# Key-by-value products per head, in 64-column tiles of the array

## What was changed

The sums of a half chunk's two pairs are formed after all of its outputs, and each pair's sum by two products, one for each head: 48 weight columns and 48 columns of values, with the result on partitions 0 to 47 or 64 to 111. Before, one product of 112 weight columns and 96 columns of values made both blocks and the two across. The blocks across are no longer written; VectorE clears the bank once at the start, and the first half chunk waits for that.

```diff
+                nc.vector.memset(ps_yu[0:ROWS, 1, 0:C], 0.0).then_inc(sums_zero, 1)
...
-                for u in range(2):
-                    hp = 2 * par + u
+                for hp in (2 * par, 2 * par + 1):
                     if c:
                         nc.tensor.matmul(y[:, pair_cols(hp)], fkq[:, n % RING, 2, hp, :], state[:, hp, :],
                                          start=True, stop=False)
                     for r in range(2):
                         cols = slice((2 * hp + r) * D, (2 * hp + r + 1) * D)
-                        mm = nc.tensor.matmul(y[:, cols], scores[:, par, r, u, :], v[:, n % RING, cols],
+                        mm = nc.tensor.matmul(y[:, cols], scores[:, par, r, hp % 2, :], v[:, n % RING, cols],
                                               start=c == 0, stop=c == 0 or r == 1)
-                    if c < NC - 1:
-                        mm = nc.tensor.matmul(ps_yu[0:ROWS, 1, pair_cols(hp)], kd_rows[:, par, u, :],
-                                              v[:, n % RING, pair_cols(hp)], start=True, stop=True)
+                if c < NC - 1:
+                    if g == 0:
+                        pe.wait_ge(sums_zero, 1)
+                    for hp in (2 * par, 2 * par + 1):
+                        for r in range(2):
+                            cols, rows = slice((2 * hp + r) * D, (2 * hp + r + 1) * D), slice(64 * r, 64 * r + D)
+                            mm = nc.tensor.matmul(ps_yu[rows, 1, cols], kd_rows[:, par, hp % 2, rows],
+                                                  v[:, n % RING, cols], start=True, stop=True)
                 mm.then_inc(y_done, 1)
```

More of the change, by code:

```diff
@@ L109, in attention_and_first_mlp @@
         y_done, state_added, state_done = attn_sem("y_done"), attn_sem("state_added"), attn_sem("state_done")
-        x_rows = attn_sem("x_rows")
+        x_rows, sums_zero = attn_sem("x_rows"), attn_sem("sums_zero")
         max_done, max_turned = attn_sem("max_done"), attn_sem("max_turned")
```

## The computation

```python
def _attn_ref(q, k, v, f_logit):
    B, H, S, D = q.shape                      # 4, 8, 768, 48
    f = 1.0 / (1.0 + np.exp(-f_logit))
    state = np.zeros((B, H, D, D), dtype=np.float32)
    y = np.zeros_like(q)
    for t in range(S):
        state = f[:, :, t, :, None] * state + np.einsum('bhd,bhe->bhde', k[:, :, t], v[:, :, t])
        y[:, :, t] = np.einsum('bhd,bhde->bhe', q[:, :, t], state)
    return y.astype(np.float32)

def _moe_ref(x, U, V, w_ch1, w_ch2):
    u = x + (x.transpose(0, 2, 1) @ U @ V).transpose(0, 2, 1)
    return u + np.maximum(u @ w_ch1, 0.0) @ w_ch2
```

## Where the time went without the edit

| | |
|---|---|
| median of 3 runs (lowest to highest) | 770.33 us (769.53 to 774.32) |
| profiled execution, its own time | 766.8 us |
| its span | 764.9 us |
| TensorE busy (matmuls) | 729.7 us, 95% |
| TensorE weight loads | 699.0 us, 91% |
| VectorE busy | 409.3 us, 54% |
| ScalarE busy | 238.4 us, 31% |
| GpSimd busy | 121.6 us, 16% |
| mean granted TensorE clock | 0.965 |

### Its profile

The page is one execution under the profiler, slowest core; times in us unless marked ns, Lnnn a source line. Parts: engine busy times, 40 slices in busy tenths (PEclk is TensorE's granted clock), DMA queues, the critical chain, the costliest instruction groups (busy, mean ns, idle before and its releaser), DMA issues. The chain is left out here.

```text
span 764.9 us, 11360 instructions
## 1 busy us (share of the span) xinstructions
PE 729.7 (95%) x4537; PEld 699.0 (91%) x4537; DVE 409.3 (54%) x761; ACT 238.4 (31%) x456; POOL 121.6 (16%) x138
## 2 busy tenths in 40 slices
PE   8768999999999999999999999989999999999992
PEld 7757899999999998999998999979999999998992
DVE  7964784655664655753633323256654655556251
ACT  5443552332531422431311312146114114204110
POOL 2122650000010000100000010234012103203000
PEclk9966799999999999999999899999999999999996
DMA  6539110212211113110000120070030030010001
GB/s 175 167 110 278 47 46 27 78 47 70 79 47 40 63 47 96 51 60 24 32 1 32 63 83 31 1 276 3 1 123 2 1 101 24 1 50 13 1 21 48
DMA packets 28238, 47.04 MB, mean 62 GB/s; under 512 B 3024, under 2 KB 17360, under 8 KB 28176
## 3 DMA queue, kind: packets, MB, share of 16 engines
q1 hardware_dynamic: 24976, 41.50, 17.2%
q10 hardware_dynamic: 3200, 4.72, 1.7%
HBM read 36.77 MB, written 9.44 MB: 60 GB/s over the span
## 5 line engine op out<-in xcount | busy, mean ns | idle before, releaser
L43 PE MATMUL ps_m<-uT_h,w_h 128*128 128x384 f32 x288 | 100.3, 348 | 0.0
L43 PE MATMUL ps_m<-hid_h,w_h 128*128 128x384 f32 x288 | 99.0, 344 | 0.0
L45 PE MATMUL ps_m<-uT_h,w_l 128*128 128x384 f32 x288 | 97.4, 338 | 0.0
L44 PE MATMUL ps_m<-uT_l,w_h 128*128 128x384 f32 x288 | 97.4, 338 | 0.0
L45 PE MATMUL ps_m<-hid_h,w_l 128*128 128x384 f32 x288 | 96.6, 335 | 0.0
L44 PE MATMUL ps_m<-hid_l,w_h 128*128 128x384 f32 x288 | 96.5, 335 | 0.0
L557 DVE SCALAR_TENSOR_TENSOR hid_l<-ps_m,hid_h 128x384 fp32r<-128x384 f32 x96 | 52.5, 555 | 65.4 <-ACT hid_h L37 65.4
L37 ACT ACTIVATE hid_h<-ps_m 128x384 fp32r<-128x384 f32 x96 | 47.3, 493 | 125.7 <-PE ps_m L45 125.7
L43 PE MATMUL psum<-w_sgT_h,vn_h 128*128 128x384 f32 x192 | 64.1, 334 | 0.0
L44 PE MATMUL psum<-w_sgT_l,vn_h 128*128 128x384 f32 x192 | 64.1, 334 | 0.0
L45 PE MATMUL psum<-w_sgT_h,vn_l 128*128 128x384 f32 x192 | 64.1, 334 | 0.0
(11 more groups left out here) (147 smaller groups left out, 1514.2 us busy)
## 6 DMA issues: line engine op xcount, KB each, us to landing
fkq<-fkq_dram SPq DMA_DIRECT2D x72, 224.0 KB, 2.9
v<-v_rows_dram SPq DMA_DIRECT2D x24, 192.0 KB, 3.0
w_raw<-moe_w_ch_dram SPq DMA_DIRECT2D x8, 576.0 KB, 7.2
x_dram<-stage ACTq DMA_DIRECT2D x8, 576.0 KB, 3.2
out_dram<-o_sb SPq DMA_DIRECT2D x24, 192.0 KB, 1.9
x_a<-x_dram SPq DMA_DIRECT2D x2, 1152.0 KB, 5.8
w_sgT_raw<-moe_w_sgT_dram SPq DMA_DIRECT2D x6, 384.0 KB, 6.2
x_b<-x_dram SPq DMA_DIRECT2D x2, 1152.0 KB, 7.5
```

Of the source, the lines that this page charges most:

```text
L43: nc.tensor.matmul(out, lh, rh, start=start, stop=False)
L44: nc.tensor.matmul(out, lh, rl, start=False, stop=False)
L45: return nc.tensor.matmul(out, ll, rh, start=False, stop=stop)
```

## Timing with the edit

Slower: a run takes 1.1% more time than it did.

| | before | after |
|---|---|---|
| median of 20 executions each | 775.11 us | 780.13 us |
| lowest to highest | 763.30 to 786.70 us | 774.30 to 786.29 us |
| mean of the 20 | 774.9 us | 779.1 us |
| profiled execution: time, span, granted clock | 766.8 us, 764.9 us, 0.965 | 780.91 us, 779.0 us, 0.941 |

The ratio is 1.0106, with a 95% interval of 1.0069 to 1.0143; it leaves out executions more than 1.5% above the fastest of the same kernel, which takes away half of those of the kernel before, while the medians of all 20 stand 0.65% apart. The kernel became slower, by about 4 to 8 us.

The account below looks back on a forecast made before the run. TensorE was taken to bound the kernel from 69 us; per half chunk, minus 0.40, plus about 0.25, plus 0.25 to 0.3 us gave plus 0.1 us, times 40 about 4 us: 774 us, likely 764 to 782.

Parts of the forecast that it names:

- TensorE sets the end from 69 us on, so what the products take there counts one for one: Between 190 and 310 us TensorE is busy 119.51 of 120 us, so a half chunk's product time goes straight into the total.
- Eight narrow instructions take about 0.25 us, halfway between tiles that overlap and tiles that don't: Per half chunk, four narrow products in eight instructions cost about 0.25 us, replacing wide products that take 0.40 us.
- the 0.04 to 0.05 us that the prediction worked out for products one after the other: Time of each 48-column instruction without overlap, taken from intervals that seem to follow columns loaded; about 0.36 us for eight.
- Going into the 64-column mode and out of it takes 0.25 to 0.3 us: Per half chunk, judged from the scores' row halves: 0.1 us extra going in, about 0.2 us leaving.
- The sum: plus 0.1 us for a half chunk, 4 us in all: Per half chunk: minus 0.40, plus about 0.25, plus 0.25 to 0.3 us; times 40 half chunks, about 4 us.
- The prediction's 763 us for a free switch and full overlap: Favourable case for all half chunks: mode switch costs nothing and two tiles work fully at once; time near 763 us.
- In the opening stretch VectorE absorbs part of it: In the opening stretch, VectorE absorbs part of the added product time; no separate size was given.
- The time of 774 us, 4 us above the kernel before: Whole kernel: 774 us, likely 764 to 782; chance 0.55 within 1%, 0.32 slower and 0.13 faster by over 1%.

## Looking back

### Why the prediction was wrong: the clock was left out

**The main cause.** The change makes the clock fall early. With narrow products in the opening stretch, where the attention of batch 0 runs alone, TensorE's granted clock fell from 2.4 to 1.2 GHz at about 25 us in the profile, instead of at about 45 us, and a chunk of the attention took 10.5 us instead of 7.5; that lost 6.3 us of the profiled span. With narrow products only in that stretch the kernel took 776.4 us, ratio 1.0112 to the kernel before (0.3 to 2.0% by the interval), and its profiled span was 6.4 us longer; with narrow products everywhere else and wide ones there, 771.4 us, ratio 1.0018. With each narrow product made three times over in that stretch, which is nothing but extra work, it took 772.7 us (the kernel before 777.1 beside it) against 780.1 us for the change as it is, at granted clocks of 0.960 to 0.969 against 0.933 to 0.952. The change with three idle-time products ahead of each half chunk of that stretch instead of one took 772.6 us.

**It is a matter of how often.** The kernel before has executions at a low clock too: 31 of 49 had a mean clock of 0.931 to 0.950 and took 780.3 us in the mean, the other 18 had 0.959 or more and took 768.1 us. Of the changed kernel none of 20 executions came above 0.952, nor did any of the 6 with narrow products in the opening stretch alone; the mean of the 20 is 779.1 us. So the change takes away the good executions and leaves the others about as they were. Where in the execution the clock fell is known only for the profiled ones. A profiled execution at 0.948, with wide products formed after all outputs, had the early fall; one at 0.954, of the kernel before with three idle-time products, had none and was low at two later places. That the early fall lies behind most of the 31 is therefore argued and not shown. The page of the kernel before was of a good one (766.8 us), which is why the two profiles stand 14.1 us apart and the medians only 5.

**The 14.1 us of the two profiled spans.** By the starts of the scores: from chunk 2 to chunk 6 the changed kernel took 47.67 us (23.66 to 71.33) against 41.40 (22.42 to 63.82), 6.3 us more, under the early fall. From chunk 18 to chunk 20 it took 4.7 us more (36.63 us from 306.31 against 31.96 from 298.26), under a second low stretch at about 315 to 325 us that the kernel before didn't show in its profile. Some 1.2 us lie ahead of chunk 2, about 2 us in all the rest. The second low stretch doesn't need the change: the kernel before with three idle-time products shows it in its profile at the same place, and takes 36.54 us for the same two chunks. Whether the change makes it more frequent is not shown.

**Step by step.**

- *TensorE sets the end from 69 us on, so what the products take there counts one for one.* It holds, but there is little to count: about 2 us.
- *Eight narrow instructions take about 0.25 us, halfway between tiles that overlap and tiles that don't.* They take about 0.2 us: made three times over, each instruction more took 0.022 us, where the wide products took 0.40 us for a half chunk. That is half of the 0.04 to 0.05 us that the prediction worked out for products one after the other; whether two tiles overlap or the load of 48 columns is short by itself, no run tells.
- *Going into the 64-column mode and out of it takes 0.25 to 0.3 us.* In took 0.1 us as forecast, out about 0.1 and not 0.2 (an estimate: the group and the way out took 0.31 us, less eight times 0.022); the group with both took 0.40 us, the time of the wide products. The Trainium skill, "TensorEngine Tiling (Array Packing)", Key Properties, says that changing the tiling mode drains TensorE. The 0.50 us in place of 0.41 ahead of the group agrees. By the Trainium skill, same page and section, different tiles can load and multiply in parallel. No run here shows that apart from the short step of 0.022 us.
- *The sum: plus 0.1 us for a half chunk, 4 us in all.* The term was too large. A chunk amid the MLP products took 20.94 us against 20.80, which is 0.07 us for a half chunk and 2 us for thirty; at a mean clock of 0.941 six executions of the changed kernel took 780.0 to 780.9 us and two of the kernel before 778.5 and 778.6. So the change's own cost is about 2 us, as an estimate; with three idle-time products in both kernels the times at like clocks overlap and scatter by several us, so that they show no difference of this size. (The prediction's 763 us for a free switch and full overlap is 761.5 by its own terms, 0.18 us in place of 0.40, forty times.)
- *In the opening stretch VectorE absorbs part of it.* This is the step that failed. It let product time fall into TensorE's waits for VectorE, asked no more than that, and put the effect on the clock at nothing without a reason, though the profile of the kernel before showed the clock fall to 0.50 in this very stretch, at 45 us. In its place the runs showed the fall at about 25 us with narrow products and a loss of 6.3 us from chunk 2 to chunk 6, with TensorE and no longer VectorE setting the pace from the fall on.
- *The time of 774 us, 4 us above the kernel before.* It lay near the measured rise of the mean (4.2 us) by luck, since the sum had no clock in it; against the first three executions, which it started from, the kernel took 9.8 us more, partly because their median of 770.3 us was low for the kernel before (median of 20: 775.1).

**What stays open.** Why the clock falls earlier with narrow products. TensorE is at work no less ahead of the fall: between 17 and 24 us the two profiles show nearly the same busy time (5.39 and 5.29 us), a half chunk's outputs and sums take 1.70 us with narrow products and 1.72 with wide ones, and only the clock that follows differs. The runs show that more products, narrow or full-array, keep the clock up, and that the switches alone don't bring it down.

### What to carry to other kernels

Where a profile shows TensorE's clock at half in some stretch, price a change there twice: by its instructions, and by what the clock does afterwards; other products on an engine that waits for others can cost far more than their own time (here 7.5 us came back when the narrow products were made three times over, to no other use). Look at time against granted clock of each execution before you read a difference of 1% from two single profiles: two groups of executions 12 us apart moved the median here by how often each came. And compare kernels at equal clock when you ask what a change itself costs, but only for differences of several us: at the same mean clock of 0.946 the kernel before took 774.2 to 781.1 us.

### What the hardware showed that was not expected

- Products in alternate 64-column tiles (48 weight columns, 48 columns of values) followed one another at 0.022 us an instruction, against 0.10 to 0.11 us for full-array float32 products with 112 and 128 weight columns. The Trainium skill, "TensorEngine Tiling (Array Packing)", Instruction Overhead, puts an overhead of about 60 cycles on each matmul. At 2.4 GHz that is an estimate of 0.025 us, and the measured step is a little shorter.
- A low stretch of the clock went on while TensorE was at work throughout: in the changed kernel the clock stayed at 0.50 from 31 to 45 us while TensorE showed 7.00 us busy out of 7.00 in both windows.
- Executions of one kernel differ by up to 20 us (766.2 to 786.9), most of it with the mean granted clock (0.967 to 0.931).
- A kernel can be low in clock at several places, and the mean over an execution doesn't tell which: with wide products formed after all outputs 0.948 came with a fall at about 23 us; in the kernel before with three idle-time products 0.954 came with low stretches at 193 to 206 and 312 to 322 us, and the clock of the opening stretch was full up to 52 us.
